# Recurrent attention, SoLU layer and routed experts on one core: r, k and w over 128 partitions, and the first chunk's order of work

### Which function is being tuned?

```python
for t in range(S):                                  # attention, S = 768
    cur = np.einsum('bhd,bhe->bhde', u[None] * kt, vt)
    y[:, :, t] = np.einsum('bhd,bhde->bhe', rt, state + cur)
    state = wt[:, :, :, None] * state + np.einsum('bhd,bhe->bhde', kt, vt)

h = x @ w_in                                        # 384 -> 1024
e = np.exp(h - h.max(-1, keepdims=True)); sm = e / (e.sum(-1, keepdims=True) + 1e-09)
solu = h * sm
ln = (solu - solu.mean(-1)) / np.sqrt(var + 1e-06) * g_ln
x = ln @ w_out                                      # 1024 -> 384

for e in range(E):                                  # one expert for each token, E = 8
    mask = expert_idx == e                          # argmax of x @ w_gate
    out[mask] = gate_w[mask, None] * (np.maximum(x[mask] @ w1[e], 0.0) @ w2[e])
```

### What does the change do?

- r, k and w come from the host with 128 partitions instead of 2 x 48: rows 48 to 63 and 112 to 127 are zeros, and the memsets that zeroed 32 partitions of the two buffers are gone. A chunk's load is one transfer of r and k and one of w, each with a semaphore of its own. TensorE's first level waits for r and k, the first `decay` for w.
- The load of W_in is issued right behind chunk 0's r, k and w; `load_rows(1)` ahead of `load(1)`.
- In chunk 0, A[0] is set to zero by VectorE at the start. GpSimd writes the diagonal into A[1], and VectorE copies it into A[0] under the mask of the diagonal behind level 4; `bonus(0)` moves from ahead of level 0 to behind level 2.
- The low part of W_in is computed by VectorE in four pieces between chunk 0's levels instead of by GpSimd.
- The first quarter of the column means' matmuls comes ahead of level 5 instead of behind it.

```diff
 def load(g):
-    for hh in (1, 0):
-        if g < 2 and hh == 0:
-            sp.wait_ge(s[f"zeroed{g}"], 1)
-        sp.dma_start(RKW[g % 2][rows(hh), :, :], rkw[g, hh, :, :, :]).then_inc(rkw_in[g % 2], 16)
+    sp.dma_start(RKW[g % 2][:, 0:2, :], rkw[g, :, 0:2, :]).then_inc(rk_in[g % 2], 16)
+    sp.dma_start(RKW[g % 2][:, 2, :], rkw[g, :, 2, :]).then_inc(w_chunk_in[g % 2], 16)
...
 load(0)
+sp.dma_start(WIN_RAW[:, :, :], w_in.rearrange("(k p) f -> p k f", p=P)).then_inc(s["win_in"], 16)
 load_rows(0)
 sp.dma_start(U, u_rows).then_inc(s["u_in"], 16)
 load_v(0)
-sp.dma_start(WIN_RAW[:, :, :], w_in.rearrange("(k p) f -> p k f", p=P)).then_inc(s["win_in"], 16)
...
+sp.wait_ge(s["c0_ready"], 1)
+load_rows(1)
 sp.wait_ge(s["win_split"], 4)
 load(1)
-sp.wait_ge(s["c0_ready"], 1)
-load_rows(1)
...
 def diagonal(g):
     pool.wait_ge(s["c0_ready"], g + 1)
     if g >= 2:
         pool.wait_ge(s["y_done"], g - 1)
-    nc.gpsimd.tensor_tensor(A[g % 2][:, :, :].rearrange("p (h x) t -> p h x t", h=2),
+    elif g:
+        pool.wait_ge(s["diag_merged"], 1)
+    nc.gpsimd.tensor_tensor(A[g % 2 if g else 1][:, :, :].rearrange("p (h x) t -> p h x t", h=2),
...
-    pool.wait_ge(s["win_high"], 1)
-    for i in range(4):
-        lo, hi, of = (...)
-        nc.gpsimd.tensor_tensor(lo, of, hi.bitcast(f32), ALU.subtract).then_inc(s["win_split"], 1)
-    pool.wait_ge(s["win_split"], 4)
-    nc.gpsimd.memset(RKW[1][32:64, :, :], 0.0).then_inc(s["zeroed1"], 1)
...
-    nc.vector.memset(RKW[0][32:64, :, :], 0.0).then_inc(s["zeroed0"], 1)
+    nc.vector.memset(A[0][:, :, :], 0.0).then_inc(s["a0_zeroed"], 1)
...
+    def win_low(i):
+        dve.wait_ge(s["win_high"], 1)
+        lo, hi, of = (x.rearrange("p k f -> p (k f)")[:, quarter(i)] for x in (WIN[1], WIN[0], WIN_RAW[:, :, :]))
+        nc.vector.tensor_tensor(lo, of, hi.bitcast(f32), ALU.subtract).then_inc(s["win_split"], 1)
+
+    def diagonal_merged():
+        dve.wait_ge(s["diag_filled"], 1)
+        dve.wait_ge(s["lev_copied"], LV - 1)
+        fence(dve)
+        nc.vector.copy_predicated(A[0][:, :, :], IDJ[:, :].bitcast(u32).unsqueeze(1).to_broadcast([P, 2 * H, C]),
+                                  A[1][:, :, :]).then_inc(s["diag_merged"], 1)
...
# VectorE's order in chunk 0
-bonus(0)
 decay, scores, pyramid (0)
 decay, scores, pyramid (1)
+win_low(0)
 decay, scores, pyramid (2)
+bonus(0)
+win_low(1)
 decay, scores, pyramid (3)
+win_low(2)
+win_low(3)
 decay, scores, pyramid (4)
+diagonal_merged()
 decay, scores, pyramid (5)
...
# TensorE's order in chunk 0
 levels(g, 4)
+column_means(0)        # 2 of the 8 row blocks of W_out
 levels(g, 5)
-column_means()
+column_means(1), (2), (3)
...
# host
-"rkw": np.concatenate([by_chunk(r), by_chunk(k), by_chunk(w)], axis=3),     # NG, 2, 48, 3, W
+"rkw": np.concatenate([by_chunk(r), by_chunk(k), by_chunk(w)], axis=2),     # NG, 128, 3, W, padded with zeros
```

More of the change, by code:

```diff
@@ L127, in build @@
         RANK = PM[0][:, 0:2 * E].rearrange("p (i e) -> p i e", i=2)
-        names = ("rkw0_in", "rkw1_in", "v0_in", "v1_in", "rkr_in", "u_in", "wg_in", "gln_in", "win_in", "wout_in",
-                 "zeroed0", "zeroed1", "consts", "ident_ready", "consts_f", "mask_step", "mask_made", "mask_ready", "win_high", "win_split", "gw_ready",
+        names = ("rk0_in", "rk1_in", "w0_in", "w1_in", "v0_in", "v1_in", "rkr_in", "u_in", "wg_in", "gln_in", "win_in", "wout_in",
+                 "consts", "ident_ready", "consts_f", "mask_step", "mask_made", "mask_ready", "win_high", "win_split", "gw_ready",
                  "mean_done", "wc_ready", "wct_done", "wct_copied", "wl_done", "wl_copied", "wout_high", "wl_high", "wout_split",
-                 "z_step", "z_ready", "c0_ready", "diag_filled",
+                 "z_step", "z_ready", "c0_ready", "a0_zeroed", "diag_filled", "diag_merged",
                  "lev_done", "lev_copied", "decayed", "t_done", "state_read", "y_done", "y_copied", "kt_done", "kt_copied", "kv_done",
@@ L143, in build @@
         s = {n: sem(n) for n in names}
-        rkw_in = [s["rkw0_in"], s["rkw1_in"]]
+        rk_in = [s["rk0_in"], s["rk1_in"]]
+        w_chunk_in = [s["w0_in"], s["w1_in"]]
         v_in = [s["v0_in"], s["v1_in"]]
@@ L364, in _ @@
             diagonal(0)
-            pool.wait_ge(s["win_high"], 1)
-            for i in range(4):
-                lo, hi, of = (x.rearrange("p k f -> p (k f)")[:, quarter(i)] for x in (WIN[1], WIN[0], WIN_RAW[:, :, :]))
-                nc.gpsimd.tensor_tensor(lo, of, hi.bitcast(f32), ALU.subtract).then_inc(s["win_split"], 1)
-            pool.wait_ge(s["win_split"], 4)
-            nc.gpsimd.memset(RKW[1][32:64, :, :], 0.0).then_inc(s["zeroed1"], 1)
-            pool.wait_ge(s["zeroed1"], 1)
+            pool.wait_ge(s["diag_filled"], 1)
             nc.gpsimd.affine_select(out=LOWER, in_=LOWER, compare_op=ALU.is_gt, fill=0.0,
@@ L504, in decay @@
                     dve.wait_ge(s["decayed"], n)
+                else:
+                    dve.wait_ge(w_chunk_in[g % 2], 16 * (g // 2 + 1))
                 rk = view(RKW[g % 2][0:G, 0, 0:1], b, [[W - b, 2], [2 * b, W // 2 // b], [1, b]])
@@ L520, in scores @@
                     dve.wait_ge(s["mask_ready"], 2 * l + 2)
-                if l == 0:
+                if l == 0 and g == 0:
+                    dve.wait_ge(s["a0_zeroed"], 1)
+                elif l == LV - 1 and g == 0:
+                    dve.wait_ge(s["diag_merged"], 1)
+                elif l == 0:
                     dve.wait_ge(s["diag_filled"], g + 1)
@@ L645, in _ @@
                     pyramid(g, 1)
+                if g == 0:
+                    win_low(0)
                 if here:
@@ L975, in levels @@
                 if l == 0:
-                    pe.wait_ge(rkw_in[g % 2], 32 * (g // 2 + 1))
+                    pe.wait_ge(rk_in[g % 2], 16 * (g // 2 + 1))
                 else:
@@ L1008, in outputs @@
                 pe.wait_ge(s["lev_copied"], (g + 1) * LV)
+                if g == 0:
+                    pe.wait_ge(s["diag_merged"], 1)
                 for turn in range(2):
@@ L1124, in rank, with column_means @@
                                  skip_group_check=True).then_inc(s["rank_done"], 1)
-            def column_means():
-                pe.wait_ge(s["gw_ready"], 1)
-                for j in range(KF):
+            def column_means(part):
+                if part == 0:
+                    pe.wait_ge(s["gw_ready"], 1)
+                for j in range(2 * part, 2 * part + 2):
                     last = nc.tensor.matmul(PH[:, 0:DM], MEAN, WC[:, j, :], start=(j == 0), stop=(j == KF - 1))
-                last.then_inc(s["mean_done"], 1)
+                if part == 3:
+                    last.then_inc(s["mean_done"], 1)
             def wc_transposed(k):
@@ L1200, in _ @@
                     levels(g, 4)
+                if g == 0:
+                    column_means(0)
                 if last_one:
@@ L1209, in _ @@
                 if g == 0:
-                    column_means()
+                    for part in range(1, 4):
+                        column_means(part)
                 if here:
@@ L1296, in by_chunk @@
     def by_chunk(a):
-        a = a.reshape(B, HP, 2, NG, C, D).transpose(3, 2, 5, 1, 0, 4)
-        return a.reshape(NG, 2, D, 1, W)
+        a = a.reshape(B, HP, 2, NG, C, D).transpose(3, 2, 5, 1, 0, 4).reshape(NG, 2, D, 1, W)
+        return np.pad(a, ((0, 0), (0, 0), (0, P // 2 - D), (0, 0), (0, 0))).reshape(NG, P, 1, W)
     def by_rows(a):
```

### What does the profiler show before the change?

How to read it: one execution, slowest core, us unless ns; L and a number is a source line. 1 busy time by engine, 2 the same in 40 slices (tenths; PEclk the granted TensorE clock), 3 DMA queues, 4 the chain that set the end, 5 groups by cost and what they waited for, 6 DMA issues and landing times.

```text
span 845.8 us, 24997 instructions
## 1 busy us (share of the span) xinstructions
PE 733.2 (87%) x10051; PEld 647.5 (77%) x10052; DVE 466.6 (55%) x836; ACT 300.1 (35%) x574; POOL 351.8 (42%) x367
## 2 busy tenths in 40 slices
PE   0488889999999998899998923998999999999994
PEld 0467778888887886788877722897988889898993
DVE  2582787887888788788776462153436435500000
ACT  4221433323333343332343400443444444444441
POOL 6650133251431536425133121455556655545552
PEclk9995799999999999999999975999999999999997
DMA  9514050541525515074000076135333434111100
GB/s 257 128 57 95 3 114 21 114 88 57 124 53 158 119 37 114 26 183 94 8 18 21 1 207 215 46 120 186 100 121 100 148 113 136 52 47 35 37 25 10
DMA packets 28985, 75.92 MB, mean 90 GB/s; under 512 B 3739, under 2 KB 14278, under 8 KB 27745
## 3 DMA queue, kind: packets, MB, share of 16 engines
q1 hardware_dynamic: 22688, 57.83, 26.3%
q0 software_dynamic: 5632, 15.99, 5.8%
q10 hardware_dynamic: 576, 0.79, 0.3%
HBM read 63.36 MB, written 12.62 MB: 90 GB/s over the span
## 4 chain that ended last, share of the span: by engine, by line
PE 66%; issue 11%; DVE 10%; DMA 5%; POOL 4%; ACT 2%; POOLq 1%; SPq 1%; DVEq 0%; ACTq 0%
PE PH L1244 12%; PE PL L1266 12%; PE PH L1074 11%; PE PM L1107 9%; PE PL L988 8%; PE PL L1018 2%; PE PL L1252 2%; DMA RAW<-in_w 2%; DVE RKW L507 2%; PE PL L1046 1%; PE PL L1004 1%; DVE NMAX L559 1%; PE PL L1094 1%; DVE T L514 1%; DVE A L524 1%
## 5 line engine op out<-in xcount | busy, mean ns | idle before, releaser
L1266 PE MATMUL PL<-WB,LNT 128*128 x744 | 140.5, 345 | 4.5 <-POOL LNT L443 2.4
L1244 PE MATMUL PH<-WB,XT 128*128 x558 | 140.4, 405 | 3.1 <-POOL XT L435 3.1
L1266 PEld LDWEIGHTS PL<-WB,LNT 128*128 128x128 f32 x744 | 131.3, 192 | 5.9 <-issue 5.9
L1074 PE MATMUL PH<-WB,XT 128*128 128x512 f32 x432 | 120.5, 426 | 11.4 <-DVE XT L552 11.1
L1244 PEld LDWEIGHTS PH<-WB,XT 128*128 128x128 f32 x558 | 104.1, 191 | 27.1 <-issue 3.8
L988 PE MATMUL PL<-RKW 48*64 48x32 f32 x4608 | 88.9, 228 | 40.2 <-DVE A L524 20.4
L988 PEld LDWEIGHTS PL<-RKW 48*64 48x64 f32 x4608 | 80.5, 143 | 56.2 <-issue 37.0
L727 DVE CAST WB<-RAW 128x512 fp32r<-128x512 f32 x84 | 46.2, 563 | 135.7 <-PE PH L1244 78.7
L1107 PE MATMUL PM<-WB,LNT 128*128 128x394 f32 x576 | 116.7, 357 | 3.0 <-DVE LNT L582 3.0
L1107 PEld LDWEIGHTS PM<-WB,LNT 128*128 128x128 f32 x576 | 107.2, 196 | 5.1 <-DVE WB L487 2.1
L1074 PEld LDWEIGHTS PH<-WB,XT 128*128 128x128 f32 x432 | 83.3, 201 | 32.9 <-DVE XT L552 15.6
(11 more groups left out here) (154 smaller groups left out, 994.2 us busy)
## 6 DMA issues: line engine op xcount, KB each, us to landing
RAW<-in_w SPq DMA_DIRECT2D x32, 768.0 KB, 4.7
RKW<-in_rkw SPq DMA_DIRECT2D x24, 576.0 KB, 7.3
RAW<-in_rk_rows SPq DMA_DIRECT2D x12, 768.0 KB, 7.7
RKW<-xs POOLq DMA_DIRECT2D x33, 193.0 KB, 2.7
V<-in_v SPq DMA_DIRECT2D x12, 384.0 KB, 10.0
RKW<-in_w_in SPq DMA_DIRECT2D x1, 1536.0 KB, 12.0
RAW<-in_w_out SPq DMA_DIRECT2D x1, 1536.0 KB, 15.3
xs<-A SPq DMA_DIRECT2D x5, 193.0 KB, 3.4
```

What stands on the lines that cost most here:

```text
L1074: last = nc.tensor.matmul(PH[:, 512 * half:512 * half + 512], XT[m % 2][x][:, k * P:(k + 1) * P], WIN[w][:, k, 512 * half:512 * half + 512 ...
L1244: last = nc.tensor.matmul(PH[:, 512 * half:512 * half + 512], XST[x][:, k * P:(k + 1) * P], WB[:, bass.ds(off + (w * WSZ + k * F + 512 * h ...
L1266: last = nc.tensor.matmul(PL[:, F + 512 * par:F + 512 * par + DM], HRT[x][:, k * P:(k + 1) * P], WB[:, bass.ds(off + ((2 + w) * WSZ + k * ...
```

### How long did it take before?

| | us |
|---|---|
| median of three runs (lowest, highest) | 843.29 (841.82, 848.08) |
| the profiled execution's own time | 847.37 |
| its span | 845.8 |

### What was predicted before the run?

The change was taken to act in the first 50 us, bound by latencies, not TensorE's throughput: 10 to 11 us won, 2 charged, 1.5 won, so centring and everything behind come 9 to 12 us earlier; 832.5 us, range 826 to 840.

### What happened to the run time?

The edit saved 3.2% of the run time.

| | before | after |
|---|---|---|
| median, us (lowest, highest) | 844.45 (841.82, 848.08) | 817.96 (812.96, 822.98) |
| ratio, 95% interval | | 0.9684 (0.9613 to 0.9754) |
| span of the profiled execution, us | 845.8 | 811.3 |

The kernel is 26.5 us faster, with an interval of 21 to 33 us. The two profiled executions lie further apart, 34.5 us: the one after is the fastest of its four, the one before (847.37) is above its kernel's median.

A forecast was written before the change was run, and what follows sets the result against it.

The forecast's parts named there:

- The start: First 50 us, a chain of latencies: without the diagonal ahead of level 0, centring of W_out starts some 9 to 12 us earlier.
- the first masked copy: Chunk 0, level 0: starts at about 10 to 11 us instead of 21.4, winning 10 to 11 us.
- The slow start of the loads before: Input queue at the start: 93 to 216 GB/s during 48-partition pieces, about 400 afterwards; 128 partitions should run nearer to that.
- VectorE's added work: Chunk 0's levels: W_in's low part, head sums and merge mostly fit VectorE's 2 us waits per level; 2 us charged.
- The means moved ahead of level 5: Chunk 0, ahead of level 5: they fill a gap in which TensorE waits 2.03 us; 1.5 us won.
- the sum for the start: Copy 10 to 11 us won, VectorE's work 2 us charged, means 1.5 us won: centring some 9 to 12 us earlier.
- everything behind it moves up by as much: All behind centring, mostly TensorE's work, and chunk 1's loads move up by the start's 9 to 12 us.
- The way to the other side: VectorE stalls and a lower clock eat the gain; time stays at about 842 us; within 1% 0.30, slower 0.04.
- VectorE's stall for late loads: Part of the counter-case: VectorE, holding W_in's low part in program order, stalls for late loads; no separate size given.
- the granted clock: Part of the counter-case: a lower granted clock in the next chunks eats the rest of the gain; no separate size given.

### Why was the prediction right at the start and wrong in the sum?

The prediction gave 832.5 us, range 826 to 840; the kernel takes 817.96, 26.5 us less than before instead of 11.

**The main cause, outright.** Three things add up. Moving the diagonal behind level 4, together with the earlier loads, starts the centring of W_out, and all that follows, 12.9 us earlier. The 128-partition layout shortens the loads of every chunk (v's, the last, lands 6.3 us after its issue instead of 9.7), and with that TensorE's next 16 KB of instructions arrive earlier: 8.3 us of stops inside the levels of five later chunks are gone. From chunk 1 to the routing table the kernels of the new layout are 8.6 us shorter on the mean, 5.3 us of it idle time of TensorE, which waits more for VectorE instead, and 3.3 us shorter matmuls. The remaining 5 us or so of the median are not explained; the profile has a higher granted clock in chunk 1, and its cause is open.

**The start: right.** It was said that nothing of the diagonal would stand ahead of level 0, that r and k would land at 6 to 7 us, and that the first masked copy would come at 10 to 11 instead of 21.4. They landed at 6.5, and the copy came at 9.67. The slow start of the loads before was put down to their 48 partitions alone; a part of it was that the second piece waited until 4.32 us for a memset. VectorE's added work was charged with 2 us, and the five levels behind the first copy lost 2.0 (level 5 ends 9.7 us earlier, the first copy 11.75). The means moved ahead of level 5 were credited with 1.5 us and brought about 2.4: from the end of level 5 to their own end it now takes 4.1 us instead of 7.3, since a quarter of them stands ahead of level 5 and TensorE reaches the full clock at 31.6 us instead of 45.8; but that quarter took 2.9 us, more than the gap that it was to fill, and held up level 5 by about 0.8 us, which is part of the 2.0. So the sum for the start came out in part because its errors cancel. Centring 9 to 12 us earlier was forecast, 12.9 measured. With the diagonal alone put back ahead of level 0 the copy waits until 21.5 us again, centring until 46.0, and the kernel takes 833.0 us.

**The step that failed: "everything behind it moves up by as much".** The prediction treated what lies behind the start as untouched, and counted the layout as a faster first load. So it forecast a start 9 to 12 us earlier (12.9 measured) and nothing beyond it, where the kernel won 13.6 us more. The layout acts on the loads of all 12 chunks. That those loads have slack against the data they bring (a chunk's r, k and w land long before its level 0) was taken for their having no effect. They do have one: on the instruction stream, whose packets move just behind them. In the trace before, the clue was there to be read: 8.3 us of idle time at the level's matmuls that no semaphore ended, in every second chunk. With the layout alone undone in the changed kernel those gaps are back (8.5 us), centring comes 6.5 us later, and the time is 832.4, which is 14.4 more; the later centring and the 8.6 us of the later chunks make 15.1. With the layout alone in the kernel before, the gaps are gone, centring is 3.3 us earlier, and the time falls by 8.8 us, with an interval of 3.5 to 14.7 that holds the sum of 3.3 and 8.6, 11.9.

**The way to the other side did not come.** VectorE's stall for late loads is not in the trace: W_in's high part is done at 14.4 us, and the low part starts at 16.2, when VectorE's own work before it ends. And the granted clock, named there as what might eat the gain, gave some instead. Chunk 1 takes 42.7 us after and 52.4 before, at a granted clock of 0.88 instead of 0.74; from centring to its end, 7.7 of 9.1 us are the same matmuls at a higher clock. But the six other kernels measured lie between, at 45.7 to 49.5, and the two profiled runs are at the two ends. Taken from the medians, 26.5 - 12.9 - 8.6 leaves 5 us for it, with an uncertainty as large; with the medians that the kernel before had in the later experiments, 841 to 842 us, it would be 2 to 3.

**What stays open.** Why TensorE's clock falls in chunk 1 at the places that it does. With every load of the changed kernel held back by 15.5 us the time rose by 13.8 us for a centring 14.9 us later, so most of what was won is not tied to the moment. Filling one idle gap of TensorE in the kernel before cut the half-clock stretch in the profile from 17.1 to 6.8 us; its two comparable runs, 835.90 and 841.30 us against 841.35, do not show whether that saves time. A lead: the two profiles with the longest chunk 1, 52.4 us in the kernel before and 49.5 in it with the layout alone changed, are the two in which TensorE stops for 0.9 us without a semaphore inside the state's matmuls, 2.5 and 3.2 us ahead of the fall; two single profiles do not make it a cause. Open too is what the instruction packet waits for: that it waits behind the loads is inferred from its place, just behind them in both traces. That the layout makes the gaps come and go is shown, and that TensorE goes on 1.2 to 1.6 us after the packet's end is in every trace.

### What carries over to other kernels?

Look at idle time that no semaphore ends: if it sits at the same place of a long unrolled program in many rounds, compare the time of the instruction queue's packets with the loads in flight there. A load that has slack for its data may still hold up the instructions, so its shape (all 128 partitions) is worth its zero rows: here, in this kernel, 8.6 us behind the start. Do not expect the whole of such idle time back, since the engine may run into its next wait: 9 us of stops gone made 5.3 us less idle time. And take a late step off the front of a chain only together with what stands behind it in the other engines' order: the same late merge of the diagonal, put alone into the kernel before, made it 1.1% slower (850.1 us), because GpSimd's next job, and the loads that waited for it, moved back with it.

### What did the runs show of the hardware?

- Instruction transfers can stall TensorE. A 16 KB packet, 1.0 to 1.2 us on its queue, began 9.3 to 10.5 us after the loads ahead of it were issued, and TensorE stood idle for 1.27 to 2.10 us and went on 1.3 to 1.5 us after the packet's end, five times. The Trainium skill ("Runtime: NRT & Kernel Launch", Instruction fetch mechanics) says that each sequencer refills its instructions in blocks of 16 KiB on a DMA queue of its own and that the cost is mostly hidden. The size agrees; mostly hidden it was in the changed kernel, where stops of up to 0.5 us are left (3.5 us from chunk 1 to the table); in the kernel before such stops came to 11.4 us, 8.3 of them in the levels.
- The bytes say little of a load's cost: with zero rows a third more bytes were loaded for r, k and w (1,536 KB a chunk instead of 1,152, in 128 partitions instead of twice 48), and the input queue's share of the DMA engines' span fell from 26.3% to 22.8%.
- The granted clock of the page reads full in the first slices, while the rows there are at the low level: a level takes 1.93 us until the full clock is first recorded (45.8 us before, 31.6 after) and 1.14 us behind it, while a level inside a stretch recorded at half clock (71.5 us before) takes 1.93 us too.
